# Embedding row through ScalarE's queue, and attention scores in 64-column squares, in an attention and mixture-of-experts kernel

## The diff under test

- The embedding and tau are loaded by ACT's queue, as ACT's first two instructions, and no longer by SP. The embedding goes to the last slot of `scores` (partitions 0 to 7), not to `larger_of`.
- On PE the three preps of unit 0 come first, then the wait for the scaled embedding and its four transposes, then the first scores; the wait for `emb_ready` stands after those scores.
- ACT runs one element through Exp (an `activation` on `act_tick`) ahead of its first prep copy.
- Each score matmul of two-head groups is cut in two: 64 columns of weights each, into output partitions 0 to 63 and 64 to 127. With the two heads this makes four squares of 64 x 64. The mixed groups (L651) stay as they are.

```
@@ SP
             load_raw(0)
-            sp.dma_start(larger_of[0:E, :, :].rearrange("p a n -> p (a n)")[:, 0:DM], emb).then_inc(emb_in, 16)
-            sp.dma_start(col8[:, 7:8], tau.partition_broadcast(E)).then_inc(emb_in, 16)
             load_vals(0, 0)
@@ PE, score
                     wait(pe, larger_done, T - 1 + hh if hf == 0 else 0)
-                    pe.matmul(sc[n % 2][:, 0:HS], q_t[of, u % 2, g_ * P:(g_ + 1) * P], k_t[of, j, keys],
-                              start=True, stop=True).then_inc(sc_half, 1)
+
+                    for at in range(0, P, D):
+                        mm = pe.matmul(sc[n % 2][at:at + D, 0:HS], q_t[of, u % 2, g_ * P + at:g_ * P + at + D],
+                                       k_t[of, j, keys], start=True, stop=True)
+                    mm.then_inc(sc_half, 1)
@@ PE, start
             pe.wait_ge(consts, 2)
+            pe.wait_ge(zeroed, 3)
+            for r in range(3):
+                prep(0, r)
             pe.wait_ge(emb_scaled, 1)
             for c in range(KD):
-                last = pe.transpose(mlp_ps[0][:, c * E:(c + 1) * E], larger_of[0:E, :, :].rearrange("p a n -> p (a n)")[:, c * P:(c + 1) * P], ident[0:E, 0:E])
+                last = pe.transpose(mlp_ps[0][:, c * E:(c + 1) * E], raw_emb[:, c * P:(c + 1) * P], ident[0:E, 0:E])
             last.then_inc(emb_tr, 1)
 
-            pe.wait_ge(zeroed, 3)
-            pe.wait_ge(emb_ready, 1)
-            for r in range(3):
-                prep(0, r)
             score(0, 0)
             score(0, 1)
+            pe.wait_ge(emb_ready, 1)
@@ ACT, start
+            act.dma_start(raw_emb, emb).then_inc(emb_in, 16)
+            act.dma_start(col8[:, 7:8], tau.partition_broadcast(E)).then_inc(emb_in, 16)
             act.wait_ge(emb_in, 32)
...
             act.wait_ge(zeroed, 3)
 
+            act.activation(act_tick[:, 0:1], act_tick[:, 1:2], ACT.Exp)
             for r in range(3):
                 prep(0, r)
```

More of the change, by code:

```diff
@@ L390, in piece @@
             return slice(KD * F + f * DM, KD * F + (f + 1) * DM)
+        raw_emb = scores[0:E, NSC - 1, 0:DM]
         block = ctx.enter_context(nc.Block())
@@ L1050, in w_in_high @@
                 act.copy(win_h[:, c, i * PIECE:(i + 1) * PIECE], raw).then_inc(win_hs, 1)
+            act.dma_start(raw_emb, emb).then_inc(emb_in, 16)
+            act.dma_start(col8[:, 7:8], tau.partition_broadcast(E)).then_inc(emb_in, 16)
             act.wait_ge(emb_in, 32)
-            act.activation(probs[0:E, 0, 0:DM], larger_of[0:E, :, :].rearrange("p a n -> p (a n)")[:, 0:DM], ACT.Square, accum_out=col8[:, 0:1]).then_inc(emb_sq, 1)
+            act.activation(probs[0:E, 0, 0:DM], raw_emb, ACT.Square, accum_out=col8[:, 0:1]).then_inc(emb_sq, 1)
             act.wait_ge(emb_sq, 1)
@@ L1360, in _ @@
             chain.link(dve.reciprocal(col8[:, 3:4], col8[:, 6:7]))
-            dve.tensor_scalar(larger_of[0:E, :, :].rearrange("p a n -> p (a n)")[:, 0:DM], larger_of[0:E, :, :].rearrange("p a n -> p (a n)")[:, 0:DM], col8[:, 3:4], None, ALU.mult).then_inc(emb_scaled, 1)
+            dve.tensor_scalar(raw_emb, raw_emb, col8[:, 3:4], None, ALU.mult).then_inc(emb_scaled, 1)
             dve.wait_ge(emb_tr, 1)
```

## What the kernel has to compute

```
scores = scale * q @ k.T                       # per batch and head, 576 x 576
kth = the 32nd largest score of each row
scores = where(scores >= kth, scores, -1e9); attn = softmax(scores)
x = (attn @ v), heads side by side             # 2304 x 512
h = x @ w_in; g = where(h > 0, h, exp(min(h, 0)) - 1); x = g @ w_out     # d_ff 2048
xn = x / (norm(x) + 1e-6); en = expert_emb / (norm(expert_emb) + 1e-6)   # 8 experts
logits = xn @ en.T / tau; expert_idx = argmax(logits); probs = softmax(logits)
out = probs[expert_idx] * (relu(x @ w1[expert_idx]) @ w2[expert_idx])
```

## The kernel as it stood

| | |
|---|---|
| median of 3 runs | 1219.2 us (1217.15 to 1220.05) |
| the profiled execution's own time | 1218.86 us |
| its span, first to last instruction | 1217.1 us |
| PE busy | 1137.3 us, 93% |
| DVE busy | 916.3 us, 75% |
| ACT busy | 732.7 us, 60% |
| POOL busy | 563.0 us, 46% |
| mean granted clock of PE | 0.967 |

### Profiler output for the unedited kernel

How to read it: one execution, slowest core, us unless ns; L and a number is a source line. 1 busy time by engine, 2 the same in 40 slices (tenths; PEclk the granted TensorE clock), 3 DMA queues, 4 the chain that set the end, 5 groups by cost and what they waited for, 6 DMA issues and landing times. The chain is left out here.

```text
span 1217.1 us, 23909 instructions
## 1 busy us (share of the span) xinstructions
PE 1137.3 (93%) x7271; PEld 901.5 (74%) x7271; DVE 916.3 (75%) x3405; ACT 732.7 (60%) x1720; POOL 563.0 (46%) x768
## 2 busy tenths in 40 slices
PE   4667799999999999999999999999999999999997
PEld 2444587787678788767877876788887788888886
DVE  4989999889998988998898899886148565436351
ACT  3666677577668667766766866775353354436341
POOL 3787856545655654666555566564000112121211
PEclk9766799999999999999999999999999999999999
DMA  6410011110001111000111100000052166235411
GB/s 220 119 41 12 6 25 26 25 42 7 12 16 38 25 26 45 9 8 15 38 25 34 39 7 7 22 8 2 18 208 85 52 235 235 100 144 187 163 35 40
DMA packets 80356, 73.00 MB, mean 60 GB/s; under 512 B 60454, under 2 KB 60454, under 8 KB 79728
## 3 DMA queue, kind: packets, MB, share of 16 engines
q1 hardware_dynamic: 74096, 56.13, 14.7%
q0 software_dynamic: 3520, 10.75, 2.6%
q10 hardware_dynamic: 2624, 4.72, 1.1%
HBM read 62.14 MB, written 10.22 MB: 59 GB/s over the span
## 5 line engine op out<-in xcount | busy, mean ns | idle before, releaser
L543 POOL TENSOR_TENSOR probs<-scores,probs 128x576 f32<-128x576 f32 x144 | 204.0, 1417 | 256.4 <-ACT probs L971 256.3
L723 PE MATMUL mlp<-g,wout 128*128 128x320 f32 (+1 forms) x1024 | 278.6, 414 | 1.5 <-issue 1.2
L1227 DVE MAX8 top<-larger_of 128x8 f32<-128x288 f32 x576 | 246.0, 448 | 1.4
L723 PEld LDWEIGHTS mlp<-g,wout 128*128 128x128 f32 x1024 | 186.4, 191 | 65.3 <-issue 24.7
L1236 DVE MATCH_REPLACE8 larger_of<-top,larger_of 128x288 f32<-128x288 f32 x432 | 189.2, 443 | 0.0
L714 PE MATMUL mlp<-x_h,win_h 128*128 128x256 f32 (+1 forms) x512 | 163.4, 319 | 10.4 <-ACT mlp L1038 5.2
L964 ACT COPY scores<-sc 128x288 f32<-128x288 f32 x288 | 103.3, 404 | 84.8 <-PE sc L659 69.6
L714 PE MATMUL mlp<-x_h,win_l 128*128 128x256 f32 (+1 forms) x512 | 151.8, 296 | 0.0
L714 PE MATMUL mlp<-x_l,win_h 128*128 128x256 f32 (+1 forms) x512 | 151.6, 296 | 0.0
L501 POOL TENSOR_TENSOR smaller_of<-scores 128x288 int32<-128x288 int32 x144 | 115.0, 799 | 38.0 <-ACT scores L964 18.3
L1227 DVE MAX8 top<-smaller_of 128x8 f32<-128x288 f32 x288 | 131.7, 457 | 0.0
(11 more groups left out here) (232 smaller groups left out, 2180.9 us busy)
## 6 DMA issues: line engine op xcount, KB each, us to landing
w_exp<-in_moe_w SPq DMA_DIRECT2D x16, 2048.0 KB, 14.1
raw_q<-in_q SPq DMA_DIRECT2D x64, 64.0 KB, 2.0
raw_k<-in_k SPq DMA_DIRECT2D x32, 128.0 KB, 2.3
vals<-in_v SPq DMA_DIRECT2D x32, 128.0 KB, 2.4
g<-in_moe_w_in SPq DMA_DIRECT2D x4, 1024.0 KB, 5.2
wout<-in_moe_w_out SPq DMA_DIRECT2D x1, 4096.0 KB, 14.3
x_rows<-g ACTq DMA_DIRECT2D x12, 256.0 KB, 2.0
x_rows<-g ACTq DMA_DIRECT2D x8, 192.0 KB, 2.1
```

Of the source, the lines that this page charges most:

```text
L543: pool.tensor_tensor(pr, scores[:, T % NSC, :], pr, ALU.subtract).then_inc(mask_done, 1)
L723: mm = pe.matmul(mlp_ps[bank_][:, 0:NB[blk]], wout[:, c, i * P:(i + 1) * P], g[:, c * NB[blk]:(c + 1) * NB[blk]], start=(c == 0), stop=(c ...
L1227: ins = dve.max(ranks(T, half, 8 * r, 8 * r + 8), folds(T, half))
```

## On the chip

The edit saved 0.58% of the run time.

The changed kernel takes 1211.57 us (median of 5 runs, 1209.67 to 1212.82) against 1218.27 us for the kernel before (median of 5 runs): the ratio is 0.9942 with a 95% interval from 0.9930 to 0.9954.

What follows compares the result with a forecast made beforehand. The prediction took DVE to bound the kernel before 157 us and PE from 157 to 815 us. Start 4.7 and squares 4.3 made 9.0 us, giving 1210.2 us, 0.74% less, range 1206.5 to 1216 us.

Steps and rivals of the forecast that it cites:

- The bound of each stage: DVE bounds before 157 us, PE from 157 to 815 us; from 815 us on the change touches nothing.
- The start's chain: Tau, root, preps, first copy to q_t: copy at 6.6 to 7.1 us instead of 11.86; start worth 4.7 us.
- The start's mis-sized term: Arrival of unit 1's q and k after the shortened start: no loss or some tenths, at most 1.5 us.
- The step that failed: DMA engines after `w_in`: share 0.44 of 6 us, 2.6 us of work; unit 1 wanted at about 14.6 us.
- the start's gain is mostly lost: Unit 1 or 2 arrives as late as before and DVE stands still once: about 1214.4 us, chance 10%.
- The squares: Score pairs on PE: shorter exposed weight load, 0.045 us less a pair, 4.3 us in PE's stage, bounds 0 and 6.
- the slower rival: Squares sharing rows do not run together, so a score pair needs four passes: 1258 us, chance 9%.
- the rival with the start alone: The squares in the score matmuls change nothing and only the start counts: 1214.5 us, chance 15%.

Runs made afterwards that it cites:

- start_only: The changed kernel with the four squares undone, score matmuls with 128 columns of weights as before; 1213.29 us, ratio 0.9964 to the kernel before.
- both_later: The changed kernel with SP issuing unit 1's q and k ahead of `w_in`, and `w_out` behind unit 2's q, k and v; 1208.37 us, ratio 0.9924.
- quarters: The changed kernel with each score matmul cut into four parts of 32 columns of weights, eight in a pair; 1210.63 us, ratio 0.9953 to the kernel before.
- squares_only: The kernel before with only the score matmuls cut into four squares, its start unchanged; 1215.81 us, ratio 0.9983.

## Review

### Why the prediction was right, and where its sizes were off

**The bound of each stage** was read rightly. start_only's lead stays flat while PE bounds and the squares' lead grows only there.

**The start's chain** was right to a few tenths: tau landed by 3.07 us (2.6 to 3.4 given; behind the table load ACT shows no wait), the first copy at 6.72 (6.6 to 7.1), the transposes of the embedding took no more than some 0.15 us between the last prep and the scores (0.93 us from one to the other, 0.78 before), DVE's first step 5.2 us sooner. An issue on ACT's queue took 0.62 and 0.29 us, not 0.33, and the table load came behind it at 1.77.

**The start's mis-sized term** is what was late next. I gave unit 1's arrival "no loss or some tenths, and as the bound 1.5 us". It cost 2.6 us: DVE waited 3.05 us there instead of 0.44. Some is given back because a wait of the kernel before at 43.70 us (1.09 us, for POOL's row sums) does not come again, and start_only keeps 3.9 us at T=30, where I had 4.7. The step that failed is the sentence that the transfers behind `w_in` would fit the free share of the DMA engines: from 8 to 18 us the share was 0.88 to 0.93 in the changed kernel, and unit 1 was turned at 16.99 us where 14.6 was wanted. both_later shows that the weights ahead in the queue set when units 1 and 2 arrive: with `w_in` behind unit 1 and `w_out` behind unit 2 the lead at T=30 is 5.8 us. So the rival "the start's gain is mostly lost" had the right mechanism and too large a size. Unit 2, which it names too, stalled DVE only once unit 1 was moved.

**The squares** took the 0.040 us off a pair that I had put at 0.045, and all four do run together, so the slower rival is answered. The rule of the Trainium skill (TensorE: Matmul & The Clock Gate, Part 3) that a weight load overlaps only matmuls of another row group did not hold here: loads of squares with the same rows begin 0.007 us apart. Nor did two more matmuls cost the 50 ns that the prediction estimated from the Trainium skill (TensorEngine Tiling (Array Packing), Performance Considerations); a further one begins 0.007 us behind. What quarters and the starts show is that the gain lies ahead of the second pass, as predicted. The term was still too large, 4.3 us against 2.6. Two things take from it, read in the changed kernel's trace over the tiles 30 to 142: the 96 pairs there give 3.1 us and not the 3.8 of 0.040 us each, since in some the second head's squares come late and such a pair wins only 0.01 us (0.755 to 0.744); and some 0.4 us goes into other matmuls' places, among them longer waits for DVE's `g` (5.9 us over the stage against 5.1). Besides, DVE's stage loses some 0.4 us, which I had at zero. No run takes these losses one by one.

With 3.9 for the start, 2.6 for the squares and 0.4 off, the sum is 6.1 us, which is the changed kernel's lead at T=142, and the medians say 6.7. Both terms were too large, by 0.8 and 1.7 us, so the two errors did not cancel. The range of 1206.5 to 1216 us was wide and held the rival with the start alone as well; what rules that rival out is the measured interval, which leaves out its ratio of 0.9961, and the growth of the lead in squares_only.

### What to carry to other kernels

When a chain at the start is shortened, the transfers that were just in time are the next to be late: look at the bytes ahead of them in the queue, and move weights that are needed a hundred microseconds later (`w_out`, first used at 194 us) behind all of them, not behind the first. In these traces, cutting a matmul into columns shortened only a weight load that lay open, behind a matmul of another shape; where the shapes were alike, the cut cost 0.17 to 0.25 us each time. Two parts of a change that shorten the same chain do not add up, so time each alone before giving each a price.

### What was not expected of the hardware

Behind 815 us the work is the same in all these kernels, and still the profiled executions differ by up to 3.4 us there. The changed kernel's lead at T=142 is 6.1 us and its span is 9.3 us shorter. The granted clock accounts for it. In the kernel before it was at half in two stretches, and in the changed kernel in none while PE had work. In slices of 2 us it reads 0.73, 0.50 and 0.92 from 920 us on, and 0.62 and 0.53 from 958 us on, which makes 3.4 us at half each time. Half of that, 1.7 us, is an estimate of what such a stretch costs, and the eleven new traces agree: the gain of the span goes beyond the lead at T=142 by 3.1 to 3.4 us in the four without a fall, by 1.2 to 1.9 in the five with one, and by 0.0 to 0.1 in the two that, like before, have two. Stretches of the kernel before (us, PE, PEld, DVE, ACT, POOL, clock, DMA share, GB/s):

```profile
920.00:924.00 4.00, 4.00 (x10) 2.60 (x11) 3.79 (x10) 0.00 (x0) 1.15 (x1) 0.62 0.24 66
957.00:961.50 4.50, 3.76 (x10) 2.98 (x11) 1.44 (x2) 0.49 (x1) 1.11 (x2) 0.66 0.21 58
```

Ahead of the first, PE had done 17 matmuls of 4 columns:

```profile
917.35 2.19 PE L895 MATMUL prep_ps<-ahead_load,lane_of 128*128 128x4 f32 x17
```

Ahead of the second, PE had done 20 matmuls of 52 columns (953.96 us) and then waited 0.87 us for ACT before 957.74. The changed kernel has the first row at 911.22 us and kept the full clock (2.4 GHz). In all the traces the falls lie at these two places of the program and at no other behind 815 us, and in other traces the same places went through without one. What decides it was not tried. It is a reason to judge a change of this size by medians and by leads at a fixed instruction, not by two spans.
